# A bucketed attention with two feed-forward blocks: reciprocals stored a round ahead, v laid out contiguously, and the code rows written by GpSimd

## The chip, the cores and the metric

The kernel runs on one core of one Trainium2 chip. Times are device microseconds (us) of one launch. The core's engines are TensorE (PE in the profile, its weight loads PEld), VectorE (DVE), ScalarE (ACT), GpSimd (POOL) and SyncE (SP), which here only issues DMAs.

## The reference

Two batches of eight heads, 768 positions, 64 values per head. Queries and keys are hashed by the signs of six projections; a query attends only to keys of its own bucket. Then come two feed-forward blocks, the first with a mix of each position and the one before it, the second with a gate over positions.

```python
def _attn_ref(q, k, v, proj):
    q_bits = (np.einsum('bhsd,dk->bhsk', q, proj) > 0).astype(np.int64)
    k_bits = (np.einsum('bhsd,dk->bhsk', k, proj) > 0).astype(np.int64)
    powers = 2 ** np.arange(n_bits)
    q_bucket = np.sum(q_bits * powers, axis=-1)
    k_bucket = np.sum(k_bits * powers, axis=-1)
    mask = q_bucket[:, :, :, None] == k_bucket[:, :, None, :]
    scores = np.where(mask, scale * np.matmul(q, k.transpose(0, 1, 3, 2)), -1000000000.0)
    attn = np.exp(scores - np.max(scores, axis=-1, keepdims=True))
    attn = attn / (np.sum(attn, axis=-1, keepdims=True) + 1e-09)
    return np.matmul(attn, v)

def reference(...):
    x = attention output, heads side by side: (2, 768, 512)
    x = sigmoid(xr @ w_r) * (relu(xk @ w_k) ** 2 @ w_v)   # xk, xr: x mixed with x of one position before
    return gated block: relu(x @ w_in) split in u, v; v normalised, mixed over positions; (u * v) @ w_out
```

## The kernel before

Everything is float32 in value; where a matmul needs the precision, an operand is split in a rounded high part and the rest (`part_hi` and `part_lo`, `turned_hi` and `turned_lo`, and so on). All five engines have programs written out by hand, with semaphores between them; nothing reorders them.

**One head.** A head has six tiles of 128 queries. The programs of TensorE, ScalarE and VectorE run over steps s = 6h + t, t from 0 to 5. In a step, TensorE computes a score tile (L494, four matmuls of 384 columns), transposes probabilities of four steps earlier (L505), and multiplies with the values of five steps earlier (L520). VectorE takes the row minimum of the negated scores (L828), ScalarE the exponential (L665) and the copy of the transposed tile (L672), VectorE the low part of it (L834). In step t = 1 VectorE adds epsilon to the sums of the head before and takes their reciprocals (`reciprocals`, L849 and L851); in steps 2 and 5 it copies the output of the head before out of PSUM (`evacuate`, L843).

**The mask** is part of the score matmul. The 128 contracted rows of `xq` and `xk` are 64 rows of the head and 64 code rows, one for each bucket: a query's code row is a large number in its own bucket and zero elsewhere, a key's is -1 for its own bucket. During head h the codes of head h+1 are made. In step 0 TensorE multiplies with the projections (`bit_products`, L475), in step 1 ScalarE takes the signs (`threshold`, L643), in steps 2 and 4 TensorE compares with all buckets for one half of the positions each (`code_product`, L481), and ScalarE writes the code rows from PSUM: the keys' in steps 2 and 4 (`key_codes`, L650), the queries' in steps 3 and 5 (`query_codes`, L655). There is one PSUM bank for all of this, `m_ps`; the semaphore `misc_free` hands it back. TensorE starts head h+1 only when the queries' codes of step 5 are written (`misc_free`) and the head's operands are placed (`placed`).

**SyncE** runs one round per head h, in this order: `place(h+1)`, six DMAs that move the high and low parts of the queries and keys into `xq`, `xk`, `yq`, `yk` (L284 to L290); `load(h+3)` and `load_v(h+2)` from HBM (L271, L272, L275); `spread_recips(h-1)`, which stores the reciprocals in HBM, 768 elements of 4 bytes (L296), waits until they have landed, and reads them back over 64 partitions (L301); and `carry_output(h-1)`, which moves half of the output across partitions (L307). A wait of SyncE holds all that stands behind it.

**GpSimd** runs one round per head h: `scale_output(h-2)` adds the two halves of the output (L389) and multiplies with the spread reciprocals (L392, L394); `split_qk(h+2)` scales and splits queries and keys (L361, L366, L368); `split_v(h+1)` does so with the values (L377, L379); twelve of the rounds end with a piece of the feed-forward weights (`weight_columns`, L403). It waits for each of its own instructions before the next that reads it.

After head 15 the feed-forward blocks follow (L550 for their matmuls); the first eight tiles of channel mixing fill the eight PSUM banks before any of them has to be handed back. The change doesn't touch them.

Of the kernel before, what the change touches and what calls it, by code (L numbers as in the profile page):

```python
# [14 lines left out]
P = 128  # L15
# [25 lines left out]
def build(nc, q_t, k_t, v, proj, mu_k, mu_r, w_k, w_v, w_r, w_in, w_sp_t, b_sp, w_out, consts, out, B):  # L41
# [15 lines left out]
    with ExitStack() as ctx:  # L57
# [89 lines left out]
        prob = at("prob", [P, T, S], F32)  # L147
        turned_hi = at("turned_hi", [P, 3, S], F32R)
        turned_lo = at("turned_lo", [P, 3, S], F32R)

        x2 = Arena(xm_at, after_inputs)
        x2_hi = x2("x2_hi", [P, KT, S], F32R)
# [40 lines left out]
        v_splits = sem("v_splits")  # L193
        misc_ready = sem("misc_ready")
        misc_free = sem("misc_free")
        st_ready = sem("st_ready")
        min_done = sem("min_done")
        exp_done = sem("exp_done")
# [69 lines left out]
        @block.sync  # L268
        def _(sp):
            def load(h):  # L270
                sp.dma_start(raw[0:D, h % 2, :], q_t[h:h + 1, :, :].rearrange("h d s -> (h d) s")).then_inc(loaded[h % 2], 16)  # L271
                sp.dma_start(raw[D:P, h % 2, :], k_t[h:h + 1, :, :].rearrange("h d s -> (h d) s")).then_inc(loaded[h % 2], 16)  # L272

            def load_v(h):
                sp.dma_start(v_raw[:, h % 2, :, :], v[h:h + 1, :, :].rearrange("h (t p) d -> p (h t) d", p=P)).then_inc(v_loaded[h % 2], 16)  # L275

            def place(h):

                b = h % 2
                q_rows, k_rows = slice(0, D), slice(D, P)  # L280
                done, before = (first_split, 0) if h == 0 else (splits, SPLITS * (h - 1))
                sp.wait_ge(done, before + 2)
                need(sp, st_ready, T * (h - 1))
                sp.dma_start(xk[b][0:D, :].bitcast(F32), part_hi[k_rows, b, :].bitcast(F32)).then_inc(placed[b], 16)  # L284
                sp.dma_start(xq[b][0:D, :].bitcast(F32), part_hi[q_rows, b, :].bitcast(F32)).then_inc(placed[b], 16)
                sp.dma_start(yk[b][0:D, :].bitcast(F32), part_hi[k_rows, b, :].bitcast(F32)).then_inc(placed[b], 16)
                sp.dma_start(yq[b][D:P, :].bitcast(F32), part_hi[q_rows, b, :].bitcast(F32)).then_inc(placed[b], 16)  # L287
                sp.wait_ge(done, before + 3)
                sp.dma_start(yq[b][0:D, :].bitcast(F32), part_lo[q_rows, b, :].bitcast(F32)).then_inc(placed[b], 16)
                sp.dma_start(yk[b][D:P, :].bitcast(F32), part_lo[k_rows, b, :].bitcast(F32)).then_inc(placed[b], 16)  # L290

            def spread_recips(h):

                rows, _ = halves(h)
                sp.wait_ge(recips_done, h + 1)
                sp.dma_start(recip_rows[h, :].rearrange("(t p) -> p t", p=P), recips[:, h % 2, :],  # L296
                             allow_slow_non_contiguous=True).then_inc(recips_stored, 16)
                sp.wait_ge(recips_stored, 16 * (h + 1))
                if h >= 2:
                    sp.wait_ge(x_ready, x_of(h - 2))  # L300
                sp.dma_start(recip_b[rows, :], recip_rows[h:h + 1, :].to_broadcast([D, S])).then_inc(recips_spread[h % 2], 16)  # L301

            def carry_output(h):

                rows, others = halves(h)
                sp.wait_ge(o_out, 2 * (h + 1))
                sp.dma_start(o_moved[rows, :], o_sb[others, h % 2, :]).then_inc(o_carried[h % 2], 16)  # L307

            load(0)
            load(1)  # L310
            load_v(0)
            load_v(1)
            place(0)
            load(2)
            sp.dma_start(mu[:, 0:KT], mu_k).then_inc(mu_loaded, 16)
            sp.dma_start(mu[:, KT:2 * KT], mu_r).then_inc(mu_loaded, 16)
            for h in range(n_heads + 1):
                if h + 1 < n_heads:
                    place(h + 1)
                if h + 3 < n_heads:  # L320
                    load(h + 3)
                if h + 2 < n_heads:
                    sp.wait_ge(v_splits, 2 * (h + 1))
                    load_v(h + 2)
                if h == 0:
                    sp.dma_start(wa_raw[:, 0:KT * FF].rearrange("p (c f) -> p c f", c=KT),
                                 w_k.rearrange("(c p) f -> p c f", p=P)).then_inc(wa_loaded, 16)
                if h == 1:
                    sp.dma_start(wa_raw[:, KT * FF:WA].rearrange("p (c f) -> p c f", c=KT),
                                 w_r.rearrange("(c p) f -> p c f", p=P)).then_inc(wa_loaded, 16)  # L330
                if h == 2:
                    sp.dma_start(wv_raw[:, :, :], w_v.rearrange("(c p) f -> p c f", p=P)).then_inc(wv_loaded, 16)
                if h > 0:
                    spread_recips(h - 1)
                    carry_output(h - 1)
            sp.wait_ge(x_ready, ALL_X)
            sp.dma_start(wi_raw[:, :, :], w_in.rearrange("(c p) f -> p c f", p=P)).then_inc(wi_loaded, 16)
            sp.wait_ge(group_ready, (NG - 1) * MIX_GROUPS + FT + KT)
            sp.dma_start(ws_raw[:, :, :], w_sp_t.rearrange("(c p) f -> p c f", p=P)).then_inc(ws_loaded, 16)
            sp.dma_start(b_rows[:, :], b_sp.rearrange("(a s) -> a s", a=1).to_broadcast([P, S])).then_inc(ws_loaded, 16)  # L340
            sp.wait_ge(x2_done, NG * KT + 1)
            sp.dma_start(wo_raw[:, :, :], w_out.rearrange("(c p) f -> p c f", p=P)).then_inc(wo_loaded, 16)
            n = 0
            for b in range(B):
                for t in range(T):
                    sp.wait_ge(y_done, n + 1)
                    sp.dma_start(out[b, t * P:(t + 1) * P, :], y_sb[:, n % 2, :]).then_inc(y_stored[n % 2], 16)
                    n += 1
            for m in range(2):
                sp.wait_ge(y_stored[m], 16 * n // 2)  # L350

        @block.gpsimd
        def _(pool):
# [29 lines left out]
            def scale_output(h):  # L383
# [11 lines left out]
                                   recip_b[rows, HALF - 1:HALF], ALU.mult).then_inc(x_ready, 1)  # L395
                pool.wait_ge(x_ready, x_of(h))

            def weight_columns(w):

                n = WA // WEIGHT_PARTS  # L400
                cols = slice(w * n, (w + 1) * n)
                pool.wait_ge(wa_hi_done, w + 1)
                pool.tensor_tensor(wa_lo[:, cols], wa_raw[:, cols], wa_hi[:, cols].bitcast(F32), ALU.subtract).then_inc(wa_split, 1)  # L403
                pool.wait_ge(wa_split, w + 1)
# [4 lines left out]
            for h in range(n_heads + 2):  # L409
                if h >= 2:  # L410
                    scale_output(h - 2)
                if h + 2 < n_heads:
                    split_qk(h + 2)
                if h + 1 < n_heads:
                    split_v(h + 1)
                if 0 <= h - FIRST_WEIGHTS < WEIGHT_PARTS:
                    weight_columns(h - FIRST_WEIGHTS)
# [45 lines left out]
        def _(pe):  # L463
# [19 lines left out]
            def score_tile(g):  # L483
# [4 lines left out]
                if t == 0:  # L488
                    pe.wait_ge(placed[b], PLACED * (h // 2 + 1))
                    pe.wait_ge(misc_free, MISC_USES * (h + 1))  # L490
                need(pe, exp_done, g - 1)
                for lhs, rhs, first in ((xq[b], xk[b], True), (yq[b], yk[b], False)):
                    for c in range(2):
# [140 lines left out]
        def _(act):  # L634
# [11 lines left out]
            def key_codes(h, c):  # L646

                cols = slice(HALF * c, HALF * (c + 1))
                act.wait_ge(misc_ready, MISC_USES * h + 2 + c)
                act.activation(xk[h % 2][D:P, cols], m_ps[0:D, 0:HALF], ACT.Sign, scale=-1.0, bias=code_bias[0:D, 0:1])  # L650

            def query_codes(h, c):

                cols = slice(HALF * c, HALF * (c + 1))
                act.activation(xq[h % 2][D:P, cols], m_ps[D:P, 0:HALF], ACT.Relu, scale=BIG,  # L655
                               bias=code_bias[D:P, 1:2]).then_inc(misc_free, 1)

            def exponential(g):
# [28 lines left out]
            def mixing_step(n, i):  # L687
                if i < 2 * KT:
                    mixing_input(n, i)
                if i > 0:  # L690
                    mixing_upper(n, i - 1)

            act.wait_ge(set_up, SET_UP)
            threshold(0)
            for c in range(2):
# [2 lines left out]
            for s in range(TILES + TO_VALUES):  # L698
# [6 lines left out]
                if h + 1 < n_heads:  # L705
                    if t == 1:
                        threshold(h + 1)
                    if t == 2 or t == 4:
                        key_codes(h + 1, t // 2 - 1)
                    if t == 3 or t == 5:  # L710
                        query_codes(h + 1, t // 2 - 1)
                if s == TILES:
                    act.wait_ge(mu_loaded, 32)
                    act.wait_ge(x_ready, x_of(H - 1))
# [259 lines left out]
def shape_constants(D, n_bits, T):  # L974
# [5 lines left out]
    for half in range(2):  # L980
        for side, at in ((0, D), (1, 0)):
            row = (2 * half + side) * n_bits
            c[row:row + n_bits, half * P + at:half * P + at + len(rows)] = (2 * bit - 1).T
    c[:, 2 * P:3 * P] = np.eye(P)
    return c

# [26 lines left out]
```

## Time and profile before

| what | value |
| --- | --- |
| runs of the kernel, us | 659.88, 657.87, 662.9 (median 659.88) |
| the profiled execution, us | 660.74 |
| its span, first to last instruction, us | 659.0 |
| mean granted clock of TensorE | 0.958 |
| busy: PE, PEld, DVE, ACT, POOL, us | 573.1, 535.9, 360.3, 335.4, 239.3 |
| first score tile of head 0, of head 15, us | 17.48, 302.29 |
| first matmul of channel mixing, us | 337.89 |

Times within the profile count from its first instruction. The granted clock is TensorE's, as a share of 2.4 GHz; it has two levels here, 1.2 and 2.4 GHz, so a share between is a mix over the stretch. In a time line a bracket names the idle time of the engine just before the row, and what ended it. A wait for several semaphores is put down to the one that came last.

### The profile page before, as it was taken

Reading aid. Unit: us, or ns where it says so; the run is one execution under the profiler, and the core shown is the slowest. Engines: PE = TensorE matmul, PEld = TensorE weight load, DVE = VectorE, ACT = ScalarE, POOL = GpSimd, SP = SyncE. Lnnn points to the kernel's source line nnn. Section 1 sums busy time; section 2 is a strip of 40 time slices with the busy share of each in tenths; the row PEclk is TensorE's granted clock in tenths of the full one; section 3 lists DMA queues with packets and bytes.
Section 4 is the critical chain, followed back from the end, with each engine's and each line's share of the span. In section 5 each row is a group of like instructions: output and inputs, shape, how many; then the busy total and the mean of one; then the engine's idle time right before and its main releaser. Section 6 shows DMA issues by size and latency. Waiting matters only on the chain.

```text
span 659.0 us, 9235 instructions
## 1 busy us (share of the span) xinstructions
PE 573.1 (87%) x3200; PEld 535.9 (81%) x3200; DVE 360.3 (55%) x631; ACT 335.4 (51%) x683; POOL 239.3 (36%) x220
## 2 busy tenths in 40 slices
PE   1698887868887777895749999999999999999998
PEld 1588876768787676785649999999998899889996
DVE  2476774767775566674949773544521346213450
ACT  2676785767876577774745274555420231223212
POOL 3606146654545664453149900000029936000000
PEclk9988997989998898997969999999999999999999
DMA  9959445666544576642222000000023000110002
GB/s 197 260 131 246 98 88 96 129 133 132 106 91 94 107 133 133 109 96 26 25 56 96 1 0 0 0 0 0 1 72 145 16 0 1 49 48 1 1 1 96
DMA packets 44472, 49.66 MB, mean 75 GB/s; under 512 B 28432, under 2 KB 28688, under 8 KB 44432
## 3 DMA queue, kind: packets, MB, share of 16 engines
q1 hardware_dynamic: 43984, 48.96, 33.0%
q8 instruction: 22, 0.36, 0.3%
q10 hardware_dynamic: 448, 0.20, 0.2%
q14 instruction: 18, 0.15, 0.1%
HBM read 23.93 MB, written 3.19 MB: 41 GB/s over the span
## 4 chain that ended last, share of the span: by engine, by line
PE 58%; DMA 20%; SPq 8%; DVE 5%; POOL 3%; issue 2%; ACT 2%; ACTq 0%; POOLq 0%; DVEq 0%
PE st L550 23%; DMA recip_rows<-recips 14%; PE turn L550 14%; PE o_ps L550 5%; PE m_ps L550 5%; PE st L494 3%; DMA yk<-part_lo 3%; PE o_ps L520 2%; DMA o_moved<-o_sb 2%; PE m_ps L475 2%; PE turn L505 2%; DVE turned_lo L834 1%; SPq L290 1%; DVE row_min L828 1%; SPq L287 1%
## 5 line engine op out<-in xcount | busy, mean ns | idle before, releaser
L828 DVE TENSOR_REDUCE row_min<-st 128x1 f32<-128x768 f32 x96 | 91.3, 952 | 94.2 <-PE st L494 94.2
L672 ACT ACTIVATE turned_hi<-turn 128x384 fp32r<-128x384 f32 x192 | 84.4, 487 | 80.0 <-PE turn L505 78.1
L834 DVE TENSOR_TENSOR turned_lo<-turn,turned_hi 128x384 fp32r<-128x384 f32 x192 | 98.3, 550 | 14.1 <-ACT turned_hi L672 13.5
L494 PE MATMUL st<-xk,xq 128*128 128x384 f32 x192 | 54.3, 365 | 44.4 <-DMA yk<-part_lo 35.6
L665 ACT ACTIVATE prob<-st,row_min 128x768 f32<-128x768 f32 x96 | 86.8, 904 | 11.5 <-DVE row_min L828 10.8
L389 POOL TENSOR_TENSOR o_sb<-o_sb,o_moved 64x768 f32<-64x768 f32 x16 | 29.6, 1849 | 164.8 <-DMA o_moved<-o_sb 164.8
L505 PE MATMUL turn<-ident,prob 128*128 128x128 f32 x576 | 85.9, 287 | 1.0 <-DVE turned_lo L834 1.0
L505 PEld LDWEIGHTS turn<-ident,prob 128*128 128x128 f32 x576 | 71.1, 148 | 10.9 <-issue 5.5
L520 PE MATMUL o_ps<-turned_hi,v_pair 128*128 128x384 f32 x192 | 74.4, 388 | 3.3 <-DVE o_sb L843 2.7
L494 PEld LDWEIGHTS st<-xk,xq 128*128 128x128 f32 x192 | 36.0, 200 | 49.5 <-DMA yk<-part_lo 39.1
L520 PE MATMUL o_ps<-turned_lo,v_pair 128*128 128x384 f32 x192 | 66.0, 344 | 0.0
L421 POOL TENSOR_SCALAR x_hi<-x_t 128x384 fp32r<-128x384 f32 x16 | 9.2, 576 | 123.6 <-PE st L550 111.4
L494 PE MATMUL st<-yk,yq 128*128 128x384 f32 x192 | 52.3, 355 | 0.0
L550 PE MATMUL st<-xm_hi,wa_hi 128*128 128x384 f32 x128 | 43.6, 341 | 9.3 <-ACTq L720 9.3
L550 PE MATMUL st<-xm_lo,wa_hi 128*128 128x384 f32 x128 | 43.3, 339 | 0.0
L550 PE MATMUL st<-xm_hi,wa_lo 128*128 128x384 f32 x128 | 43.3, 338 | 0.0
L864 DVE SCALAR_TENSOR_TENSOR shifted<-x_t,one_minus_mu,scaled_x 128x384 f32<-128x384 f32 x32 | 24.5, 774 | 34.3 <-ACT scaled_x L680 34.3
L520 PEld LDWEIGHTS o_ps<-turned_hi,v_pair 128*128 128x128 f32 x192 | 37.6, 196 | 4.8 <-DVE o_sb L843 3.6
L475 PE MATMUL m_ps<-part_hi,z_w 128*128 128x384 f32 x64 | 26.1, 453 | 14.1 <-DVE z_w L821 9.6
L520 PEld LDWEIGHTS o_ps<-turned_lo,v_pair 128*128 128x128 f32 x192 | 37.6, 196 | 0.0
L494 PEld LDWEIGHTS st<-yk,yq 128*128 128x128 f32 x192 | 37.6, 202 | 0.0
L908 DVE TENSOR_TENSOR square<-relu_k 128x384 f32<-128x384 f32 x32 | 18.9, 592 | 29.9 <-ACT relu_k L729 28.5
(202 smaller groups left out, 1380.7 us busy)
## 6 DMA issues: line engine op xcount, KB each, us to landing
raw<-in_q_t SPq DMA_DIRECT2D x16, 192.0 KB, 6.1
raw<-in_k_t SPq DMA_DIRECT2D x16, 192.0 KB, 6.1
v_raw<-in_v SPq DMA_DIRECT2D x16, 192.0 KB, 6.3
xk<-part_hi SPq DMA_DIRECT2D x16, 192.0 KB, 5.2
xq<-part_hi SPq DMA_DIRECT2D x16, 192.0 KB, 5.6
yk<-part_hi SPq DMA_DIRECT2D x16, 192.0 KB, 5.9
yq<-part_hi SPq DMA_DIRECT2D x16, 192.0 KB, 6.1
yq<-part_lo SPq DMA_DIRECT2D x16, 192.0 KB, 6.2
```

The source lines that it names most:

```text
L389: pool.tensor_tensor(o_sb[rows, b, :], o_sb[rows, b, :], o_moved[rows, :], ALU.add).then_inc(o_summed, 1)
L475: mm = pe.matmul(m_ps[:, 0:HALF], lhs, rhs[:, b, cols], start=(c == 0 and n == 0), stop=(c == 1 and n == 2))
L494: mm = pe.matmul(st[g % 2][:, c, 0:HALF], lhs[:, rows], rhs[:, c * HALF:(c + 1) * HALF], start=first, stop=not first)
L505: mm = pe.matmul(turn[n][:, t * P:(t + 1) * P], prob[:, (GROUP * g + t) % T, keys], ident[:, :], start=True, stop=True, is_transpose=True)
L520: mm = pe.matmul(o_ps[:, 0:HALF], v_pair[h % 3][:, 2 * i + n, :], rhs[:, u % 3, cols], start=first, stop=last)
L550: mm = pe.matmul(ps, a(k), c(k), start=(k == 0 and n == 0), stop=(k == tiles - 1 and n == 2))
L665: act.activation(prob[:, g % T, :].rearrange("p (c k) -> p c k", c=2), st[g % 2][:, :, 0:HALF], ACT.Exp, scale=-1.0, bias=row_min[:, t:t + ...
L672: act.activation(turned_hi[:, u % 3, n * HALF:(n + 1) * HALF], turn[n][:, 0:HALF], ACT.Copy).then_inc(hi_done, 1)
L828: dve.tensor_reduce(row_min[:, g % T:g % T + 1], st[g % 2][:, :, 0:HALF], AX_XY, ALU.min).then_inc(min_done, 1)
L834: dve.tensor_tensor(turned_lo[:, u % 3, cols], turn[n][:, 0:HALF], turned_hi[:, u % 3, cols].bitcast(F32), ALU.subtract).then_inc(lo_done, 1)
L864: dve.scalar_tensor_tensor(shifted[:, i % 2, :], x_t[:, n_slice(n), i % KT, 0:HALF], one_minus_mu[:, i:i + 1], scaled_x[:, i % 2, :], ALU. ...
L908: dve.tensor_tensor(square[:, g % 2, :], relu_k[:, g % 2, :], relu_k[:, g % 2, :], ALU.mult).then_inc(square_done, 1)
```

## The change

Three edits. First, the spreading of the reciprocals is cut in two: round h of SyncE stores those of head h-1 without waiting for the store, and the row is read back in round h+1, behind that round's placements. Second, v is laid out on the host so that each partition's 1536 bytes of a head are contiguous. Third, ScalarE copies the 128 rows of compared codes, keys' and queries' together, from PSUM into `matches` in SBUF, in steps 3 and 5; GpSimd makes the code rows of `xk` and `xq` from it with an addition and a limit each. For head 0 ScalarE still writes them itself. The factors that ScalarE applied are put into the constants.

```diff
+        matches = at("matches", [P, 2, HALF], F32)
...
-                sp.dma_start(v_raw[:, h % 2, :, :], v[h:h + 1, :, :].rearrange("h (t p) d -> p (h t) d", p=P)).then_inc(v_loaded[h % 2], 16)
+                sp.dma_start(v_raw[:, h % 2, :, :], v[h:h + 1, :, :, :].rearrange("h p t d -> p (h t) d")).then_inc(v_loaded[h % 2], 16)
...
-            def spread_recips(h):
-
-                rows, _ = halves(h)
+            def store_recips(h):
+
                 sp.wait_ge(recips_done, h + 1)
                 sp.dma_start(recip_rows[h, :].rearrange("(t p) -> p t", p=P), recips[:, h % 2, :],
                              allow_slow_non_contiguous=True).then_inc(recips_stored, 16)
+
+            def spread_recips(h):
+
+                rows, _ = halves(h)
                 sp.wait_ge(recips_stored, 16 * (h + 1))
...
-            for h in range(n_heads + 1):
+            for h in range(n_heads + 2):
                 if h + 1 < n_heads:
                     place(h + 1)
+                if h >= 2:
+                    spread_recips(h - 2)
                 if h + 3 < n_heads:
                     load(h + 3)
...
-                if h > 0:
-                    spread_recips(h - 1)
+                if 1 <= h <= n_heads:
+                    store_recips(h - 1)
                     carry_output(h - 1)
...
+            def code_rows(h, c):
+
+                cols = slice(HALF * c, HALF * (c + 1))
+                pool.wait_ge(misc_free, MISC_USES * h + 2 + c)
+                done = 4 * (h - 1) + 2 * c
+                pool.tensor_scalar(xk[h % 2][D:P, cols], matches[0:D, c, :], float(n_bits), 1.0,
+                                   ALU.add, ALU.min).then_inc(codes_done, 1)
+                pool.wait_ge(codes_done, done + 1)
+                pool.tensor_scalar(xq[h % 2][D:P, cols], matches[D:P, c, :], -BIG * (n_bits - 1), 0.0,
+                                   ALU.add, ALU.max).then_inc(codes_done, 1)
+                pool.wait_ge(codes_done, done + 2)
...
                 if h >= 2:
                     scale_output(h - 2)
+                if h + 1 < n_heads:
+                    code_rows(h + 1, 0)
                 if h + 2 < n_heads:
                     split_qk(h + 2)
                 if h + 1 < n_heads:
+                    code_rows(h + 1, 1)
                     split_v(h + 1)
...
                     pe.wait_ge(misc_free, MISC_USES * (h + 1))
+                    need(pe, codes_done, 4 * h)
...
+            def evacuate_matches(h, c):
+
+                act.wait_ge(misc_ready, MISC_USES * h + 2 + c)
+                need(act, codes_done, 4 * (h - 2) + 2 * (c + 1))
+                act.activation(matches[:, c, :], m_ps[:, 0:HALF], ACT.Copy).then_inc(misc_free, 1)
...
-                    if t == 2 or t == 4:
-                        key_codes(h + 1, t // 2 - 1)
                     if t == 3 or t == 5:
-                        query_codes(h + 1, t // 2 - 1)
+                        evacuate_matches(h + 1, t // 2 - 1)
...
-        "v": np.ascontiguousarray(v.reshape(B * H, S, D)),
+        "v": np.ascontiguousarray(v.reshape(B * H, S // 128, 128, D).transpose(0, 2, 1, 3)),
```

On GpSimd, the round of the third head (h = 2), before: `xk` and `xq` do not occur.

```order
L389 TENSOR_TENSOR o_sb<-o_sb,o_moved 64x768
L392 TENSOR_TENSOR x_t<-o_sb,recip_b 64x2x384
L394 TENSOR_TENSOR x_t<-o_sb,recip_b 64x1
L361 TENSOR_SCALAR raw<-raw,scale 128x768
L366 TENSOR_SCALAR part_hi<-raw 128x768
L368 TENSOR_TENSOR part_lo<-raw,part_hi 128x768
L377 TENSOR_SCALAR v_pair_79<-v_raw 128x6x64
L379 TENSOR_TENSOR v_pair_79<-v_raw,v_pair_79 128x6x64
L403 TENSOR_TENSOR wa_lo<-wa_raw,wa_hi 128x512
```

The same round now; the numbers behind `xk`, `xq` and `v_pair` tell buffers apart:

```order
L396 TENSOR_TENSOR o_sb<-o_sb,o_moved 64x768
L399 TENSOR_TENSOR x_t<-o_sb,recip_b 64x2x384
L401 TENSOR_TENSOR x_t<-o_sb,recip_b 64x1
L410 TENSOR_SCALAR xk_96<-matches 64x384
L413 TENSOR_SCALAR xq_94<-matches 64x384
L368 TENSOR_SCALAR raw<-raw,scale 128x768
L373 TENSOR_SCALAR part_hi<-raw 128x768
L375 TENSOR_TENSOR part_lo<-raw,part_hi 128x768
L410 TENSOR_SCALAR xk_96<-matches 64x384
L413 TENSOR_SCALAR xq_94<-matches 64x384
L384 TENSOR_SCALAR v_pair_79<-v_raw 128x6x64
L386 TENSOR_TENSOR v_pair_79<-v_raw,v_pair_79 128x6x64
```

Two pairs of code rows stand in the round, one ahead of the three instructions of `split_qk` and one behind them.

On SyncE, from the last placement of head 4 to the first of head 5, before:

```order
L290 DMA yk_99<-part_lo 64x768
L271 DMA raw<-in_q_t 64x768
L272 DMA raw<-in_k_t 64x768
L275 DMA v_raw<-in_v 128x6x64
L296 DMA recip_rows<-recips 128x6x1
L301 DMA recip_b<-recip_rows 64x768
L307 DMA o_moved<-o_sb 64x768
L284 DMA xk_96<-part_hi 64x768
```

The same stretch now:

```order
L292 DMA yk_99<-part_lo 64x768
L306 DMA recip_b<-recip_rows 64x768
L273 DMA raw<-in_q_t 64x768
L274 DMA raw<-in_k_t 64x768
L277 DMA v_raw<-in_v 128x384
L297 DMA recip_rows<-recips 128x6x1
L312 DMA o_moved<-o_sb 64x768
L286 DMA xk_96<-part_hi 64x768
```

The read of `recip_b` has moved from behind the store of `recip_rows` to behind the placements; what it reads there was stored a round earlier.

## Rows read from the trace of the kernel before

**Rows 1.** Waits of SyncE's DMA queue: total us, times, longest us.

```profile
SPq L301 <- DMA recip_rows<-recips: 173.5, 16, 13.8
```

**Rows 2.** Time line of SyncE, 200 to 240 us: start us, us, engine, line, operation.

```profile
217.78 0.54 SPq L296 DMA_DIRECT2D recip_rows<-recips  x1
229.49 0.46 SPq L301 DMA_DIRECT2D recip_b<-recip_rows  x1
...
230.69 0.54 SPq L284 DMA_DIRECT2D xk<-part_hi  x1
...
233.84 1.12 SPq L290 DMA_DIRECT2D yk<-part_lo  x1
```

**Rows 3.** Waits of the engines, 104 to 302 us: total us, times, longest us.

```profile
PE st L494 <- DMA yk<-part_lo: 29.4, 10, 4.8
```

**Rows 4.** Time line of TensorE: first matmuls of score tiles of six heads.

```profile
32.70 0.58 PE L494 MATMUL st<-xk,xq 128*128 128x384 f32 x2 [2.11 <-issue]
...
86.38 0.58 PE L494 MATMUL st<-xk,xq 128*128 128x384 f32 x2 [1.67 <-issue]
...
89.56 0.51 PE L494 MATMUL st<-xk,xq 128*128 128x384 f32 x2
...
201.25 0.97 PE L494 MATMUL st<-xk,xq 128*128 128x384 f32 x2 [3.35 <-DMA yk<-part_lo]
...
206.16 0.51 PE L494 MATMUL st<-xk,xq 128*128 128x384 f32 x2
...
222.09 1.01 PE L494 MATMUL st<-xk,xq 128*128 128x384 f32 x2 [4.39 <-DMA yk<-part_lo]
...
226.75 0.51 PE L494 MATMUL st<-xk,xq 128*128 128x384 f32 x2
...
302.29 1.01 PE L494 MATMUL st<-xk,xq 128*128 128x384 f32 x2 [6.18 <-DMA yk<-part_lo]
```

**Rows 5.** Windows by head: us, PE, PEld, DVE, ACT, POOL busy, PEclk, DMA, GB/s.

```profile
86.30:104.20 17.90, 14.45 (x92) 13.26 (x92) 12.79 (x23) 13.48 (x29) 8.40 (x8) 1.00 0.49 105
...
201.20:222.00 20.80, 16.18 (x92) 14.67 (x92) 12.98 (x23) 13.58 (x29) 11.01 (x11) 0.91 0.62 117
222.00:240.30 18.30, 15.92 (x92) 14.61 (x92) 12.97 (x23) 13.57 (x29) 9.30 (x9) 0.91 0.55 105
```

**Rows 6.** Time line of ScalarE: code rows of heads 1 and 11, and a copy.

```profile
27.14 0.58 ACT L655 ACTIVATE xq<-m_ps,code_bias 64x384 fp32r<-64x384 f32 x1
...
204.18 0.49 ACT L672 ACTIVATE turned_hi<-turn 128x384 fp32r<-128x384 f32 x1
...
211.61 0.57 ACT L650 ACTIVATE xk<-m_ps,code_bias 64x384 fp32r<-64x384 f32 x1
...
213.97 0.57 ACT L655 ACTIVATE xq<-m_ps,code_bias 64x384 fp32r<-64x384 f32 x1
...
218.85 0.58 ACT L655 ACTIVATE xq<-m_ps,code_bias 64x384 fp32r<-64x384 f32 x1
```

**Rows 7.** Time line of GpSimd, 200 to 222 us.

```profile
200.09 0.90 POOL L361 TENSOR_SCALAR raw<-raw,scale 128x768 f32<-128x768 f32 x1
...
203.99 0.51 POOL L377 TENSOR_SCALAR v_pair<-v_raw 128x384 fp32r<-128x384 f32 x1
...
219.65 0.18 POOL L394 TENSOR_TENSOR x_t<-o_sb,recip_b 64x1 f32<-64x1 f32 x1
```

**Rows 8.** DMA issues, 200 to 222 us: KB each, us to landing.

```profile
o_moved<-o_sb SPq DMA_DIRECT2D x1, 192.0 KB, 5.6
...
yk<-part_lo SPq DMA_DIRECT2D x1, 192.0 KB, 7.8
```

**Rows 9.** Time line of all engines: VectorE's sums and a sum of GpSimd.

```profile
208.86 0.16 DVE L849 TENSOR_SCALAR sums_eps<-sums 128x6 f32<-128x6 f32 x1
...
308.78 1.82 POOL L389 TENSOR_TENSOR o_sb<-o_sb,o_moved 64x768 f32<-64x768 f32 x1 [10.63 <-DMA o_moved<-o_sb]
...
309.38 1.25 DVE L849 TENSOR_SCALAR sums_eps<-sums 128x6 f32<-128x6 f32 x1
```

More of the change, by code:

```diff
@@ L195, in build @@
         misc_free = sem("misc_free")
+        codes_done = sem("codes_done")
         st_ready = sem("st_ready")
@@ L649, in key_codes @@
                 act.wait_ge(misc_ready, MISC_USES * h + 2 + c)
-                act.activation(xk[h % 2][D:P, cols], m_ps[0:D, 0:HALF], ACT.Sign, scale=-1.0, bias=code_bias[0:D, 0:1])
+                act.activation(xk[h % 2][D:P, cols], m_ps[0:D, 0:HALF], ACT.Sign, bias=code_bias[0:D, 0:1])
             def query_codes(h, c):
                 cols = slice(HALF * c, HALF * (c + 1))
-                act.activation(xq[h % 2][D:P, cols], m_ps[D:P, 0:HALF], ACT.Relu, scale=BIG,
+                act.activation(xq[h % 2][D:P, cols], m_ps[D:P, 0:HALF], ACT.Relu,
                                bias=code_bias[D:P, 1:2]).then_inc(misc_free, 1)
@@ L982, in shape_constants @@
             row = (2 * half + side) * n_bits
-            c[row:row + n_bits, half * P + at:half * P + at + len(rows)] = (2 * bit - 1).T
+            c[row:row + n_bits, half * P + at:half * P + at + len(rows)] = (BIG if side == 0 else -1.0) * (2 * bit - 1).T
     c[:, 2 * P:3 * P] = np.eye(P)
```

## The prediction

> **What bounds the kernel now.** I read the waits of the DMA queue first, then the waits of the engines, then the time lines of one head after another. The sixteen heads of the attention fill the first half of the span, and only they are touched. SyncE waits 173.5 us for its own reciprocal store, sixteen times [rows 1]. One round of its queue shows why this matters: the store goes out at 217.78, the row is spread at 229.49, and only after that are the operands of the next head placed, from 230.69 to 233.84 [rows 2]. A round is 11.7 us of waiting and some 8 us of issuing. TensorE pays at the head of each head: from 104 to 302 us its score matmuls wait 29.4 us in ten waits for the last placed half [rows 3].
>
> I call S the start of a head's first score tile. S is 32.70 for head 1 and 302.29 for head 15 [rows 4], so fourteen heads take 269.59 us, 19.26 each. Within a head the steps are rigid. From S to the second score tile it is 3.18 us at the full clock (86.38 to 89.56). It is 4.91 and 4.66 us after stalls of 3.35 and 4.39 us (201.25 to 206.16, 222.09 to 226.75) [rows 4]; the two matmuls of the first row take 0.97 and 1.01 us there against 0.58. The granted clock agrees: 1.00 for the head that waited 1.67 us, 0.91 for the two that waited 3.35 and 4.39 us [rows 5]. So a stall of over 3 us costs another 1.6 us, in matmuls at the lower level, 1.2 GHz, behind it.
>
> **What the change removes.** With the spread put off by one round, SyncE no longer waits 11.7 us inside a round. It is now paced by `carry_output`, which needs the second half of the head before. That is ready some 4.6 us ahead of S, so the operands of head h+1 go out around S of head h and land in its first 8 us (the longest landing in a burst of placements is 7.8 us [rows 8]), over 10 us early. The TensorE wait on them goes whole. The contiguous v turns 768 pieces of 256 B per head into 128 of 1536 B; it is loaded two heads ahead of its use and nothing waits for it, so I cost it at nothing. ScalarE loses four instructions of 0.57 us per head and gains two of 0.49 us (its 128x384 copy out of PSUM) [rows 6]: 1.3 us less.
>
> **What is late next.** TensorE may not start head h+1 before the code rows are in `xk` and `xq`. Before, ScalarE wrote them itself, the last one ending at 219.43 [rows 6], 18.2 us behind S = 201.25, and the next S could have come at once. Now GpSimd writes them, and the order above shows where: pair 0, then the three instructions of `split_qk`, then pair 1. Pair 0 needs ScalarE's copy of step 3, and all else queues behind it. So the length of a head is a chain that I add up from rows:
>
> - S to the second score tile: 3.18 us at the full clock, 4.8 us after a long stall.
> - From there to the end of ScalarE's step-3 write: 206.16 to 213.97 + 0.57 = 8.38 us [rows 4, 6]. The key codes of step 2 (0.57 us) are gone, but the next turned tile is ready only some 0.35 us sooner, and the copy is 0.08 shorter: 7.96 us. Bounds: 7.7 (all of both saved) to 8.4 (none).
> - Pair 0: 0.10 to wake, 0.51, 0.13, 0.51, 0.09 = 1.34 us. No 64x384 instruction with this shift of partitions is in the trace. The nearest is 128x384 on GpSimd, 0.51 us [rows 7]; I take it. Bounds are 0.18 (the 64x1 multiply of `scale_output`) and 0.90 (128x768), both in [rows 7]; the four of the chain then make it 1.3 us shorter or 1.6 us longer.
> - `split_qk`: 200.09 to 203.99 = 3.90 us [rows 7].
> - Pair 1 and the release of TensorE: 0.51 + 0.13 + 0.51 + 0.13 = 1.28 us.
>
> Behind the second score tile that is 14.48 us. TensorE's own work there ended, before, at 222.09 - 4.39 = 217.70, 11.54 us behind 206.16 [rows 4]; with the step-4 wait for the codes shorter by 0.42 it is 11.1. So it idles 14.48 - 11.1 = 3.4 us at every head, as long as in the stalled heads of before. The stall has a new cause, not a new size. The two stalls of over 3 us shown in [rows 4] were followed by the lower clock at once. I take the lower clock in five heads of six: 5/6 x 4.8 + 1/6 x 3.18 = 4.6. A head is then 4.6 + 14.48 = 19.1 us.
>
> GpSimd must be free when pair 0 comes, 4.6 + 7.96 = 12.6 us behind S. Behind pair 1 it does `split_v` and the weight columns (3.1 us), then the sum (1.8 us) on `o_moved`, which landed long before (5.6 us after its issue [rows 8]). Then it waits for the spread row. That is issued behind the six placements, 0.7 us after S, and lands by 7 to 8.5 us; the multiply takes 2.1 us. It is done at 10.6 at the latest: hidden, with 2 us left.
>
> This multiply now runs where VectorE adds epsilon to the sums, 2.7 us behind the second score tile, 7.3 us behind S. The trace shows one such meeting: that add took 1.25 us instead of its usual 0.16 while GpSimd's 64x768 sum ran from 308.78 [rows 9], 1.1 us more. The Trainium skill, "Advanced Engine Details and Errata", Mode Summary, says that VectorE's second SBUF port is shared with GpSimd, so that GpSimd instructions and two-port VectorE instructions block each other. The row agrees with it; by that rule alone every head in which the two meet would pay. From the rows alone I take a meeting in one head of four: 0.3 us. A head is 19.4 us.
>
> **Start and end.** Head 1 now waits as well. Its step-3 write ended at 27.14 + 0.58 = 27.72 [rows 6]; less 0.4, plus 1.34 + 3.90 + 1.28, gives S = 33.85 instead of 32.70: 1.1 us later. Behind head 15 there are no codes. The last spreads move ahead of nothing that TensorE needs, since the first eight tiles of channel mixing write eight free banks: zero, with 1 us either way for what GpSimd takes from VectorE there.
>
> **The sum.** Fourteen heads of 19.4 us are 271.6 against 269.6: 2.0 us more; with the 1.1 of the start, 3.1 us more. On the profiled execution's 660.74 us (span 659.0) that is 663.8; the median of the three runs is 659.88, 0.86 below it, and 659.88 + 3.1 gives my forecast, 663.0 us. That is 0.5%, inside the 1% that a measurement of this kernel can tell from no change. An old wait of 173.5 us goes and almost nothing is won, because a chain of equal length stood right behind it. One head more or less at the full clock moves it by 1.6 us, 0.2 us in each chain by 2.8 us: the forecast's own range is 654 to 671.
>
> **Rivals.**
> - *Slower: the multiply meets VectorE in every head.* The spread row lands some 7 us behind S and the add on the sums comes at 7.3 us, which speaks for it; that the landing behind six placements is known only within 1.5 us speaks against. Place: the add on the sums in step 1. Price: 1.1 us per head instead of 0.3, with the lower clock in all heads (4.8): 4.8 + 14.48 + 1.1 = 20.4, fourteen times 1.0 above the forecast: 677 us. It decides from about 0.5 us per head. Code rows of 0.7 us come to the same. By the skill's rule of the shared port this is what happens whenever the windows overlap.
> - *Faster: the clock holds.* If the new idle time of 3.4 us, which comes evenly, leaves the clock at 2.4 GHz, a head is 3.18 + 14.48 = 17.7 us, fourteen are 247.2: 22.4 less, 1.1 back, 639 us; half of the heads, 650. For it: the stall of 1.67 us left it there. Against: those of 3.35 us and more did not.
> - *Faster: the code rows are not on the path.* If GpSimd had pair 1 done right behind ScalarE's last copy, a head would be 3.2 + 12.6 + 1.4 = 17.2 us and the time 631. For it: GpSimd idles much of each head now; against: the written order.
> - *The spread is the late one.* If it takes the 11.7 us that the reciprocal store takes, GpSimd is 2 us late for pair 0 in each head: 690 us.
> - *It doesn't do what it says.* If SyncE still waits for the store, because it is landed later than a round allows, rounds stay at 19.3 to 20 us: 660 to 668.
>
> **How the numbers follow.** Forecast 0.45 (of it 0.04 faster by over 1%, 0.29 within, 0.12 slower by over 1%); the meeting 0.22, slower; the clock holding 0.15, faster; code rows off the path 0.06, faster; the late spread 0.06, slower; the old wait staying 0.06, within. That makes faster 0.25, within 0.35, slower 0.40. The range runs from half of the clock's gain and a little over, 646, to the meeting and a little over, 680; the code-row bounds of 0.18 and 0.90 (645 and 685) lie at its ends.
>
> **What would show it.** Right: SyncE's wait for the store nearly gone; the score wait on the placed half gone; in its place a score wait of 3 to 3.5 us on GpSimd's `xq` write; `split_qk` starting right behind pair 0; S to S about 19.4. The steps are wrong if GpSimd's code rows take clearly more or less than 0.5 us, if pair 0 waits for the spread and not for ScalarE, or if the granted clock in the heads is near 1.00. The forecast falls if S to S is under 18.5 or over 20.2 us.

## The result, and the profile after

The changed kernel takes 727.4 us (727.19 to 729.6, four runs) beside 660.5 us for the kernel before: a ratio of 1.102, 95% interval 1.097 to 1.107. I had forecast 663.0 us in a range of 646 to 680. It is 10% slower, and the profiled execution of 729.6 us (span 727.8) shows nearly all of it in the attention: the first score tile of head 15 starts at 369.56 us instead of 302.29 [rows 4], 67.3 us of the 68.8 by which the span grew.

First the waits of SyncE's queue and of the engines (total us, times, longest us), which answer to [rows 1] and [rows 3].

```profile
SPq L297 <- DVE recips L878: 111.1, 16, 9.6
SPq L312 <- DVE o_sb L870: 104.3, 16, 10.0
...
SPq L306 <- DMA recip_rows<-recips: 3.4, 2, 2.5
```

```profile
POOL xk L410 <- ACT matches L720: 115.6, 16, 13.4
PEld st L517 <- issue: 114.6, 16, 8.1
PE st L517 <- POOL xq L413: 108.5, 15, 7.8
```

The wait for the store has gone from 173.5 to 3.4 us; SyncE now waits for VectorE, which is to say that it keeps pace with the heads. The score matmuls no longer wait for a placed half at all. In its place they wait 108.5 us in fifteen waits, 7.2 us each, for GpSimd's `xq`. Where the old wait ended, a longer one stands.

Next the time line of TensorE, the score tiles of head 7 and the first of head 8, to be held against [rows 4].

```profile
181.18 0.98 PE L517 MATMUL st<-xk,xq 128*128 128x384 f32 x2 [7.37 <-POOL xq L413]
...
186.77 0.51 PE L517 MATMUL st<-xk,xq 128*128 128x384 f32 x2
...
205.08 0.98 PE L517 MATMUL st<-xk,xq 128*128 128x384 f32 x2 [7.39 <-POOL xq L413]
```

A head takes 205.08 - 181.18 = 23.90 us where it took 19.26 on average. Every one of the fifteen starts shows 0.98 us for its first two matmuls, the lower clock, after an idle time of 7.4 us (7.8 at head 1, 4.6 at head 15). From the first to the second tile it is 5.59 us, at a granted clock of 0.53, and in the 3.2 us behind that it is 1.00. In windows of one head the granted clock is 0.79, where the stalled heads of before had 0.91 [rows 5]. The columns of these two rows are those of [rows 5].

```profile
157.30:181.20 23.90, 16.53 (x93) 15.74 (x93) 12.70 (x23) 11.79 (x27) 16.10 (x14) 0.79 0.41 91
181.20:205.10 23.90, 16.51 (x93) 15.69 (x93) 12.71 (x23) 11.77 (x27) 16.12 (x14) 0.79 0.40 91
```

What TensorE waits for stands in GpSimd's time line of the same head, and in ScalarE's two copies.

```profile
194.68 1.50 POOL L410 TENSOR_SCALAR xk<-matches 64x384 fp32r<-64x384 f32 x1 [6.77 <-ACT matches L720]
196.27 1.50 POOL L413 TENSOR_SCALAR xq<-matches 64x384 fp32r<-64x384 f32 x1
197.86 0.91 POOL L368 TENSOR_SCALAR raw<-raw,scale 128x768 f32<-128x768 f32 x1
198.95 0.83 POOL L373 TENSOR_SCALAR part_hi<-raw 128x768 fp32r<-128x768 f32 x1 [0.18 <-POOL raw L368]
199.87 1.80 POOL L375 TENSOR_TENSOR part_lo<-raw,part_hi 128x768 fp32r<-128x768 f32 x1
201.75 1.49 POOL L410 TENSOR_SCALAR xk<-matches 64x384 fp32r<-64x384 f32 x1
203.33 1.50 POOL L413 TENSOR_SCALAR xq<-matches 64x384 fp32r<-64x384 f32 x1
```

```profile
194.02 0.50 ACT L720 ACTIVATE matches<-m_ps 128x384 f32<-128x384 f32 x1
...
198.34 0.50 ACT L720 ACTIVATE matches<-m_ps 128x384 f32<-128x384 f32 x1
```

The chain is the one of the prediction, link by link: ScalarE's copy of step 3 ends at 194.52, pair 0, `split_qk`, pair 1, and TensorE starts 0.25 us behind the last row. ScalarE's second copy had been done since 198.84; GpSimd came to it 2.9 us later. But each code row takes 1.50 us where I had taken 0.51, and 0.90 as the worst.

### The profile page after: what moved, and what is told of

Read it like the earlier page. It is cut to its first block, busy times and chain, and to the rows that moved or that the text cites. A ratio compares the mean times of both kernels' runs of the same rounds, so it can differ in the third digit from the quotient of the medians.

```text
span 727.8 us, 9338 instructions
## 1 busy us (share of the span) xinstructions
PE 588.0 (81%) x3200; PEld 559.5 (77%) x3200; DVE 358.6 (49%) x631; ACT 309.8 (43%) x653; POOL 328.5 (45%) x280
## 4 chain that ended last, share of the span: by engine, by line
PE 70%; POOL 19%; issue 4%; ACT 3%; DVE 3%; DMA 1%; ACTq 0%; POOLq 0%; DVEq 0%
PE st L573 21%; PE turn L573 13%; PE st L517 9%; PE turn L528 7%; POOL xq L413 6%; POOL xk L410 6%; PE o_ps L543 5%; PE o_ps L573 5%; PE m_ps L573 5%; PE m_ps L497 4%; POOL part_lo L375 3%; POOL raw L368 2%; POOL part_hi L373 2%; ACT prob L688 1%; ACT matches L720 1%
## 5 line engine op out<-in xcount | busy, mean ns | idle before, releaser
L517 PE MATMUL st<-xk,xq 128*128 128x384 f32 x192 | 58.1, 387 | 109.9 <-POOL xq L413 108.5
L410 POOL TENSOR_SCALAR xk<-matches 64x384 fp32r<-64x384 f32 x30 | 44.8, 1494 | 116.8 <-ACT matches L720 115.6
L528 PE MATMUL turn<-ident,prob 128*128 128x128 f32 x576 | 89.7, 298 | 1.3 <-DVE turned_lo L861 1.3
L528 PEld LDWEIGHTS turn<-ident,prob 128*128 128x128 f32 x576 | 77.2, 155 | 7.6 <-issue 2.5
L517 PE MATMUL st<-yk,yq 128*128 128x384 f32 x192 | 55.1, 371 | 0.0
L413 POOL TENSOR_SCALAR xq<-matches 64x384 fp32r<-64x384 f32 x30 | 44.9, 1496 | 2.5
L543 PEld LDWEIGHTS o_ps<-turned_hi,v_pair 128*128 128x128 f32 x192 | 40.6, 212 | 4.0 <-DVE o_sb L870 3.3
L517 PEld LDWEIGHTS st<-yk,yq 128*128 128x128 f32 x192 | 40.2, 215 | 0.0
L935 DVE TENSOR_TENSOR square<-relu_k 128x384 f32<-128x384 f32 x32 | 24.5, 768 | 31.1 <-ACT relu_k L756 30.6
L497 PE MATMUL m_ps<-part_hi,z_w 128*128 128x384 f32 x64 | 32.4, 556 | 9.1 <-DVE z_w L848 9.1
```

The costliest lines, as they stand in the source:

```text
L410: pool.tensor_scalar(xk[h % 2][D:P, cols], matches[0:D, c, :], float(n_bits), 1.0, ALU.add, ALU.min).then_inc(codes_done, 1)
L413: pool.tensor_scalar(xq[h % 2][D:P, cols], matches[D:P, c, :], -BIG * (n_bits - 1), 0.0, ALU.add, ALU.max).then_inc(codes_done, 1)
L497: mm = pe.matmul(m_ps[:, 0:HALF], lhs, rhs[:, b, cols], start=(c == 0 and n == 0), stop=(c == 1 and n == 2))
L517: mm = pe.matmul(st[g % 2][:, c, 0:HALF], lhs[:, rows], rhs[:, c * HALF:(c + 1) * HALF], start=first, stop=not first)
L528: mm = pe.matmul(turn[n][:, t * P:(t + 1) * P], prob[:, (GROUP * g + t) % T, keys], ident[:, :], start=True, stop=True, is_transpose=True)
L543: mm = pe.matmul(o_ps[:, 0:HALF], v_pair[h % 3][:, 2 * i + n, :], rhs[:, u % 3, cols], start=first, stop=last)
```

## The experiments

Each was compared with runs of the kernel before on its own chip, where that took 666.6 us (first four kernels) or 667.3 us (last four), some 1% more than beside the changed kernel; the ratios carry the comparison.

**The code rows with another arithmetic.** If 1.50 us is the price of adding and limiting, two multiplications bring it to 0.51, as in the row that I had gone by. The code rows then hold graded numbers, and the scores lack the mask.

```diff
-                pool.tensor_scalar(xk[h % 2][D:P, cols], matches[0:D, c, :], float(n_bits), 1.0,
-                                   ALU.add, ALU.min).then_inc(codes_done, 1)
+                pool.tensor_scalar(xk[h % 2][D:P, cols], matches[0:D, c, :], 1.0, 1.0,
+                                   ALU.mult, ALU.mult).then_inc(codes_done, 1)
...
-                pool.tensor_scalar(xq[h % 2][D:P, cols], matches[D:P, c, :], -BIG * (n_bits - 1), 0.0,
-                                   ALU.add, ALU.max).then_inc(codes_done, 1)
+                pool.tensor_scalar(xq[h % 2][D:P, cols], matches[D:P, c, :], 1.0, 1.0,
+                                   ALU.mult, ALU.mult).then_inc(codes_done, 1)
```

> The changed kernel, but both code-row instructions multiply by 1.0 twice instead of adding and limiting, so the mask is left out of the scores. Theory A (the code rows are slow by their arithmetic, add with a limit): each takes 0.51 us instead of 1.50, the head falls from 23.9 us to the 19.4 to 19.9 that the prediction's chain gives with 0.51, and the time to 663 to 672 us. Theory B (they are slow by place: half the partitions, a shift of partitions, or another engine on the same memory): they stay at 1.5 us and the time at 727.

Measured: 667.6 us, a ratio of 1.0016 (0.9977 to 1.0055). The groups of GpSimd, by line (busy us, mean ns, idle before):

```profile
L413 POOL TENSOR_SCALAR xq<-matches 64x384 fp32r<-64x384 f32 x30 | 15.3, 510 | 2.5
...
L410 POOL TENSOR_SCALAR xk<-matches 64x384 fp32r<-64x384 f32 x30 | 15.2, 506 | 103.2 <-ACT matches L720 102.0
```

and the starts of heads 1, 3, 7 and 15 in TensorE's time line:

```profile
33.73 0.81 PE L517 MATMUL st<-xk,xq 128*128 128x384 f32 x2 [3.86 <-POOL xq L413]
...
71.03 0.60 PE L517 MATMUL st<-xk,xq 128*128 128x384 f32 x2 [3.47 <-POOL xq L413]
...
150.63 0.98 PE L517 MATMUL st<-xk,xq 128*128 128x384 f32 x2 [3.44 <-POOL xq L413]
...
310.15 0.76 PE L517 MATMUL st<-xk,xq 128*128 128x384 f32 x2 [2.65 <-POOL xq L413]
```

Theory A holds, B falls: same place, same rows, same shift of partitions, and a third of the time. The rest of the prediction stands too, but for one term, with the size that it had assumed for a code row: an idle time of 3.45 us per head (forecast 3.4), a start of head 1 at 33.73 (33.85), and (310.15 - 33.73) / 14 = 19.7 us per head (19.4). The excess is in the way from S to the second tile: 5.1 us on average where the prediction had 4.6. The time shows no measurable difference from the kernel before.

**Which operation is slow.** Four forms in one kernel, told apart by their lines: 411 add then multiply, 413 multiply then add, 416 multiply then limit, 418 multiply twice. Again the mask is left out.

```diff
-                pool.tensor_scalar(xk[h % 2][D:P, cols], matches[0:D, c, :], float(n_bits), 1.0,
-                                   ALU.add, ALU.min).then_inc(codes_done, 1)
+                if c == 0:
+                    pool.tensor_scalar(xk[h % 2][D:P, cols], matches[0:D, c, :], 1.0, 1.0, ALU.add, ALU.mult).then_inc(codes_done, 1)
+                else:
+                    pool.tensor_scalar(xk[h % 2][D:P, cols], matches[0:D, c, :], 1.0, 1.0, ALU.mult, ALU.add).then_inc(codes_done, 1)
...
-                pool.tensor_scalar(xq[h % 2][D:P, cols], matches[D:P, c, :], -BIG * (n_bits - 1), 0.0,
-                                   ALU.add, ALU.max).then_inc(codes_done, 1)
+                if c == 0:
+                    pool.tensor_scalar(xq[h % 2][D:P, cols], matches[D:P, c, :], 1.0, 0.0, ALU.mult, ALU.max).then_inc(codes_done, 1)
+                else:
+                    pool.tensor_scalar(xq[h % 2][D:P, cols], matches[D:P, c, :], 1.0, 1.0, ALU.mult, ALU.mult).then_inc(codes_done, 1)
```

> The changed kernel with four forms of the code-row instruction: keys' rows add-multiply in pair 0 and multiply-add in pair 1, queries' rows multiply-limit (max) in pair 0 and multiply-multiply in pair 1; the mask is left out so. Theory A: multiply-multiply takes 0.51 us, and the three others tell whether the add or the limit makes it 1.50; if either alone does, some are 0.5 and some 1.5; if any departure from two multiplies does, three are 1.5 and a head is about 22.9 us. Theory B: all four take 1.5 us.

Measured, one run: 678.1 us; one run gives no interval, so the argument rests on the durations. Each line's own view (duration in ns: least, median, most):

```profile
L411 POOL TENSOR_SCALAR xk<-matches x15: 505/506/507, 27.8 to 316.0; 64x384 fp32r<-64x384 f32 x15
```

```profile
L413 POOL TENSOR_SCALAR xk<-matches x15: 506/507/507, 33.9 to 320.3; 64x384 fp32r<-64x384 f32 x15
```

```profile
L416 POOL TENSOR_SCALAR xq<-matches x15: 1491/1492/1500, 28.4 to 316.6; 64x384 fp32r<-64x384 f32 x15
```

```profile
L418 POOL TENSOR_SCALAR xq<-matches x15: 508/508/508, 34.5 to 320.9; 64x384 fp32r<-64x384 f32 x15
```

It is the limit alone. An addition in either place costs nothing more; `max` triples the time. `min` was not tried with a multiplication, but the changed kernel's add-then-`min` takes 1.49 us and an addition costs nothing here, so `min` is most likely as slow. Why a limit costs so much, no run shows. With one slow row of four in the chain, the idle time per head is 4.4 us, one microsecond over the 3.45 us of the kernel with none.

**The code rows back on ScalarE.** What the other two edits are worth by themselves:

```diff
-                if h + 1 < n_heads:
-                    code_rows(h + 1, 0)
...
-                    code_rows(h + 1, 1)
...
+                    if t == 2 or t == 4:
+                        key_codes(h + 1, t // 2 - 1)
                     if t == 3 or t == 5:
-                        evacuate_matches(h + 1, t // 2 - 1)
+                        query_codes(h + 1, t // 2 - 1)
```

> The changed kernel with the code rows written by ScalarE as before; what is left is the reciprocals stored a round ahead and the contiguous v. Theory C (the old wait for the placed half was real, and only the code rows give it back): a head falls to 16.6 to 17.4 us, as in the heads of the old kernel that did not wait for a placement, and the time to 625 to 636 us. Rival D (ScalarE's last code write, 18.2 us behind S, takes its place): 645 to 650 us.

Measured: 631.8 us, a ratio of 0.951 (0.942 to 0.960): C, not D. The starts of heads 8 to 10:

```profile
153.03 0.58 PE L513 MATMUL st<-xk,xq 128*128 128x384 f32 x2 [1.84 <-issue]
169.59 0.58 PE L513 MATMUL st<-xk,xq 128*128 128x384 f32 x2 [1.84 <-issue]
186.97 0.59 PE L513 MATMUL st<-xk,xq 128*128 128x384 f32 x2 [1.68 <-issue]
```

and ScalarE's last code write ahead of the second of these:

```profile
168.91 0.58 ACT L674 ACTIVATE xq<-m_ps,code_bias 64x384 fp32r<-64x384 f32 x1
```

Heads of 16.56 and 17.38 us; TensorE idles under 2 us and keeps its clock (granted 0.99 from 100 to 280 us). ScalarE's last code write is the next limit: it ends at 169.49, 0.10 us ahead of the start at 169.59, and by the same 0.10 us ahead of every other start from head 1 to head 15. In this head, at the full clock, it comes 16.5 us behind S instead of 18.2. In the kernel before it already stood 0.10 us ahead of six of the fifteen starts. If every start had come 0.10 us behind it there, the ten starts of [rows 3] would have been 11 us sooner in sum, an estimate from these ends; so of the 29.4 us only some 11 were the placement's alone. Four of the fourteen heads take 17.4 to 17.6 us, and those four have another cause, seen in head 9 on all engines:

```profile
179.91 1.81 POOL L375 TENSOR_TENSOR part_lo<-raw,part_hi 128x768 fp32r<-128x768 f32 x1
...
180.27 1.75 DVE L884 CAST wa_hi<-wa_raw 128x512 fp32r<-128x512 f32 x1
...
181.94 0.94 DVE L853 TENSOR_REDUCE row_min<-st 128x1 f32<-128x768 f32 x1
```

VectorE's cast of the weights, 0.42 us by itself, runs into GpSimd's `part_lo` and ends only 0.3 us behind it; the row minimum behind it is late, and the head with it. In these four heads the cast takes 1.73 to 1.94 us, in the other heads 0.97 at most. The two longest heads, of 18.6 and 18.2 us, are not of this kind: they have a granted clock of 0.91.

**`split_qk` ahead of both pairs**, with the slow rows:

```diff
-                if h + 1 < n_heads:
-                    code_rows(h + 1, 0)
                 if h + 2 < n_heads:
                     split_qk(h + 2)
                 if h + 1 < n_heads:
+                    code_rows(h + 1, 0)
                     code_rows(h + 1, 1)
```

> The changed kernel with split_qk ahead of both pairs of code rows in GpSimd's round, so that its 3.9 us fall in the time in which GpSimd waits for ScalarE's step-3 copy. By the prediction's chain, with 1.5 us per code row: pair 1 starts behind ScalarE's step-5 copy, 17.7 us behind S, and a head takes 20.9 us instead of 23.9, the time 685 us. If the order in the round is not what the chain passes through, the time stays at 727.

Measured: 681.8 us, a ratio of 1.024 (1.016 to 1.032). A head takes 20.7 us on average and the idle time falls from 7.4 to 4.6 us. GpSimd waits for both of ScalarE's copies now, and `split_qk` is off the chain:

```profile
170.09 1.84 POOL L375 TENSOR_TENSOR part_lo<-raw,part_hi 128x768 fp32r<-128x768 f32 x1
174.06 1.50 POOL L410 TENSOR_SCALAR xk<-matches 64x384 fp32r<-64x384 f32 x1 [2.13 <-ACT matches L719]
175.64 1.50 POOL L413 TENSOR_SCALAR xq<-matches 64x384 fp32r<-64x384 f32 x1
178.36 1.49 POOL L410 TENSOR_SCALAR xk<-matches 64x384 fp32r<-64x384 f32 x1 [1.22 <-ACT matches L719]
```

Of the 67 us that the whole change lost, 15 are left: some three quarters came back by the order of one round alone.

**The code rows alone**, without the reordered reciprocals and the new v:

```diff
...
-            def store_recips(h):
-
+            def spread_recips(h):
+
+                rows, _ = halves(h)
                 sp.wait_ge(recips_done, h + 1)
...
-                if h >= 2:
-                    spread_recips(h - 2)
...
-                if 1 <= h <= n_heads:
-                    store_recips(h - 1)
+                if h > 0:
+                    spread_recips(h - 1)
                     carry_output(h - 1)
...
```

> The old kernel with the third edit alone: the code rows by GpSimd, but the reciprocals spread in the same round and v laid out as before. Theory E (the chain through GpSimd is longer than a round of SyncE and hides all that the reordered reciprocals save): 725 to 733 us, the same as the whole change within 1%. Rival F (the two waits add, since the store's 11.7 us now stand ahead of GpSimd's output scaling, which stands ahead of the code rows): 740 us or more.

Measured: 726.6 us, a ratio of 1.090 (1.086 to 1.094). SyncE waits for the store again, and no other engine does; TensorE waits 108.8 us for `xq`, as with the whole change:

```profile
SPq L304 <- DMA recip_rows<-recips: 131.7, 14, 10.9
```

E holds. Beside the whole change (727.4 us, a ratio of 1.102 measured beside other runs of the kernel before) the two other edits save nothing in the company of the code rows; with ScalarE's code rows they save 5%.

**The contiguous v undone**, in the kernel of 631.8 us:

```diff
-                sp.dma_start(v_raw[:, h % 2, :, :], v[h:h + 1, :, :, :].rearrange("h p t d -> p (h t) d")).then_inc(v_loaded[h % 2], 16)
+                sp.dma_start(v_raw[:, h % 2, :, :], v[h:h + 1, :, :].rearrange("h (t p) d -> p (h t) d", p=P)).then_inc(v_loaded[h % 2], 16)
...
-        "v": np.ascontiguousarray(v.reshape(B * H, S // 128, 128, D).transpose(0, 2, 1, 3)),
+        "v": np.ascontiguousarray(v.reshape(B * H, S, D)),
```

> The kernel with the code rows back on ScalarE and the reciprocals a round ahead, with v laid out as in the old kernel. The prediction's step (v is worth nothing, since it is loaded two heads ahead): the same time as with the contiguous v, 627 to 635 us. Rival: the 768 pieces of 256 B hold up the placements behind them: 640 us or more.

Measured: 631.7 us, a ratio of 0.946 (0.942 to 0.950). The contiguous v is worth nothing that can be measured here.

**The cast moved to step 0**, in the kernel of 631.8 us:

```diff
-                if t == 3 and 0 <= h - FIRST_WEIGHTS < WEIGHT_PARTS:
+                if t == 0 and 0 <= h - FIRST_WEIGHTS < WEIGHT_PARTS:
                     weight_upper(h - FIRST_WEIGHTS)
```

> The kernel with the code rows back on ScalarE, the reciprocals a round ahead and the contiguous v, with VectorE's cast of a piece of the feed-forward weights in step 0 instead of step 3. Theory G (the cast waits for GpSimd's two-operand instructions: it took up to 1.94 us instead of 0.42, and heads with it 17.4 to 18.2 us instead of 16.6): in step 0 it meets GpSimd idle or in its sum, takes 0.42 us mostly, heads go to 16.6, and the time falls by 6 to 10 us, to 621 to 626. Rival H (VectorE has slack there, and the longer heads come from the clock): no change.

Measured: 628.2 us, a ratio of 0.942 (0.940 to 0.945). Its interval overlaps that of the kernel with the cast in step 3, so a gain of about 0.9% is likely but not shown, and G's 621 to 626 us were missed. The median cast fell from 0.77 to 0.42 us, as G says:

```profile
L884 DVE CAST wa_hi<-wa_raw x12: 415/417/1954, 54.1 to 241.4; 128x512 fp32r<-128x512 f32 x12
```

Most heads are then 16.55 us, but four in fourteen still take over 18 us. Those four, and no others, show 0.69 to 0.76 us for their first two matmuls in the time line instead of 0.58, and a granted clock of 0.91 over the head instead of 1.00: there H has its part.

**Both remedies**: rows of two multiplications, and `split_qk` first (the edits of the first and the fourth experiment together).

> The changed kernel with both remedies: code-row instructions of two multiplies (the limits are left out) and split_qk ahead of both pairs. By the chain: pair 1 ends 13.5 us behind the second score tile, TensorE idles 2.5 us per head, a head takes 16.7 us at the full clock and 18.2 at the lower, the time 630 to 645 us. If it came out well under the kernel with ScalarE's own code rows, moving them would be worth while with a faster instruction; if not, the move has nothing to give.

Measured: 643.8 us, a ratio of 0.968 (0.963 to 0.973), inside the range expected, and 12 us over the kernel with the code rows on ScalarE. TensorE's waits:

```profile
PE st L516 <- POOL xq L413: 40.1, 15, 2.8
```

That is 2.7 us per head, against the 2.5 that the chain gives and the 1.7 to 1.8 us of ScalarE's own rows. Even a code row of 0.51 us makes the hand-over by way of GpSimd the longer one.

## Why the prediction was wrong

**The chain was right in its order.** SyncE's wait went, the wait on the placed half went, the contiguous v gave nothing, and the new wait is where the prediction put it: a score wait on GpSimd's `xq`, `split_qk` right behind pair 0, pair 0 waiting for ScalarE and not for the spread. The multiply of `scale_output` was done long before: GpSimd idled 6.77 us between it and pair 0.

**The step that failed is the term "Pair 0" (1.34 us) and with it "Pair 1" (1.28 us).** I priced a code row by the nearest row in size, 128x384 at 0.51 us, and bounded it with a 128x768 at 0.90. All GpSimd `tensor_scalar` instructions of the kernel before are two multiplications; none limits. I went by the shape and did not ask for the operation. The pairs took 194.52 to 197.86 = 3.34 us and 201.75 to 205.08 = 3.33 us, together 4.05 us more than forecast, and the run with two multiplications shows that this is the arithmetic. With 1.50 us a row, four rows in each of fifteen rounds, the prediction's own sum gives 663.0 + 60 x 0.99 = 722 us, most of the way to 727.4. A code row clearly over 0.5 us was among its own signs of being wrong.

**The other terms of the 23.90 us**, against the forecast of 19.4: S to the second tile 5.59 against 4.6, 1.0 more; ScalarE's step-3 copy 7.75 us behind the second tile against 7.96, 0.2 less; `split_qk` 3.89 against 3.90; no meeting of VectorE's sums with the multiply (the add on the sums took 0.16 us at most) against 0.3. In sum 4.5 us per head. Head 1 starts 4.5 us later than forecast (38.30 against 33.85, the same two pairs), thirteen heads add 4.5 us each, and the last, in whose round there is no `split_qk` any more, 1.7: that makes the 64 us by which head 15 started later than forecast (369.56 against 305.45).

Of the 1.0 us to the second tile, some 0.2 come from the lower clock in all heads instead of five of six. (The mix itself is 4.53 by its own terms, not 4.6.) The other 0.8 lie in the 4.8 us itself, taken from heads 10 and 11 of the kernel before. There the granted clock up to the second tile was 0.65 and 0.67; here it is 0.53, and in the multiplications' run it went from 0.50 to 1.00. Two heads were too few to price it.

**The rivals.** The clock didn't hold. In the multiplications' run, with the idle time that I had forecast, only one head of fourteen came to its second tile at the full clock (3.20 us); the average of 5.1 us is 0.5 over my mixture. The prediction's division, by which 1.67 us leave the clock high and over 3 us lower it, is too simple already in the kernel before: heads 1 and 2, with stalls of 2.11 us [rows 4] and 1.84, had a granted clock of 0.91 too:

```profile
33.00:51.00 18.00, 15.90 (x93) 14.72 (x92) 12.47 (x22) 13.48 (x29) 0.00 (x0) 0.91 0.48 119
51.00:69.50 18.50, 16.04 (x92) 14.51 (x91) 13.62 (x23) 13.56 (x29) 10.20 (x9) 0.91 0.90 231
```

The meeting with VectorE decided nothing in the changed kernel, but it is real. The kernel before had a second one beside that of [rows 9], 0.81 us at 58.26. In the run with multiplications the add took longer than 0.16 us in five of sixteen heads, up to 1.71 us, and ended each time some 0.03 us behind GpSimd's multiply. The two heads with the longest adds, 1.71 and 1.47 us, took 15.96 and 15.67 us from the second tile to the next S, and the one between them 14.36. Over fourteen heads the adds took 0.3 us per head more than 0.16, as forecast. In the kernel of 631.8 us the cast took up to 1.94. The Trainium skill's rule that I had cited ("Advanced Engine Details and Errata", Mode Summary), that GpSimd instructions and two-port VectorE instructions block each other, agrees with these rows, though no trace shows the ports themselves. Code rows off the path I had put at 631 us; no run with GpSimd's code rows took them off it. With `split_qk` first and multiplications the time is 643.8 us, and TensorE still waits 2.7 us per head for `xq`. The slow bound of a code row, 0.90 us, was no bound: a bound from another operation bounds nothing. By the prediction's own sum it gave 685 us, which the range to 680 already left out.

## What to carry to other kernels

Price an instruction by a row with the same operation, not only the same engine and shape; where the trace has none, the upper bound is open and the range must say so. When a wait of one queue is taken away, look for the one that stands right behind it, and when work moves to another engine in the same edit, follow that engine's order up to whoever waits for it: here the reciprocals stored a round ahead were worth 5%, and the code rows on GpSimd took that and 10% more. An engine can be idle for a third of each head (GpSimd: 16.1 us busy of 23.9) and still be what the head waits for.

## What was unexpected of the hardware

GpSimd's 64x384 `tensor_scalar` took 0.51 us with multiplications and additions in any order tried, and 1.49 us when its second operation was a limit, behind an addition or a multiplication. The starts agree: the two rows of a pair start 1.59 us apart with limits (194.68 and 196.27) and 0.59 us apart with multiplications. Half the partitions and the shift to the other half cost nothing: 0.506 us with the shift and 0.510 without in the multiplications' run, beside 0.51 for 128x384 [rows 7].

After an idle time of 4.6 us, in the run with `split_qk` first and slow rows, TensorE's first matmuls were sometimes still at the full clock and the clock fell behind them: at 161.22 the first row shows 0.59 us and not 0.98, and yet the second tile came 4.8 us later, at 166.00, as after the stalls of before; the granted clock up to there was 0.64.

```profile
161.22 0.59 PE L516 MATMUL st<-xk,xq 128*128 128x384 f32 x2 [4.63 <-POOL xq L413]
...
166.00 0.52 PE L516 MATMUL st<-xk,xq 128*128 128x384 f32 x2
```

So the length of the first row doesn't tell whether a stall costs clock; the granted clock of the window and the way to the second tile do.
